# Loading the chunk rows from SyncE's DMA queue instead of GpSimd's

## The edit

`load_row` moves from GpSimd's program to SyncE's. Row 0 is issued behind the constants, row 1 behind `load_t12(1)` before the first slot, and row c + 1 behind `load_t12(c + 1)` at the end of slot c. The buffer, the semaphores and the waits are as they were.

```diff
+            def load_row(c):                      # SyncE
+                if c >= 1:
+                    sp.wait_ge(S["ysmm"], c)
+                sp.dma_start(a_row, a_in[:, 2 * c:2 * c + 2, :]).then_inc(S["row"], 16)
@@ SyncE, slot(c)
                     load_tb(c // 2 + 1)
                 if c + 1 < PAIRS:
                     load_t12(c + 1)
+                    load_row(c + 1)
@@ SyncE, before the slots
             sp.dma_start(cst[:, :], const_in).then_inc(S["const"], 16)
+            load_row(0)
             load_kt(2)
...
             load_tb(1)
             load_t12(1)
+            load_row(1)
             for c in range(1, PAIRS + 1):
                 slot(c)
@@ GpSimd
-            def load_row(c):
-                if c >= 1:
-                    pool.wait_ge(S["ysmm"], c)
-                pool.dma_start(a_row, a_in[:, 2 * c:2 * c + 2, :]).then_inc(S["row"], 16)
...
                 expert_piece_moves(c, 7, 8)
-                if c + 1 < PAIRS:
-                    load_row(c + 1)
                 expert_piece_moves(c, 8, 13)
...
             load_out_t(6)
-            load_row(0)
...
             triangle(0)
-            load_row(1)
             triangle(1)
```

## The computation

```python
def _attn_ref(q, k, v, beta):                 # batch 4, heads 8, seq 768, head_dim 48
    k_n = k / (np.linalg.norm(k, axis=-1, keepdims=True) + 1e-06)
    for t in range(S):
        y[:, :, t] = np.einsum('bhd,bhde->bhe', q[:, :, t], state)
        v_old = np.einsum('bhde,bhd->bhe', state, kt)
        state = state + bt[:, :, :, None] * np.einsum('bhd,bhe->bhde', kt, vt - v_old)

def _moe_ref(x, w_a, w_b, w_out):             # x (3072, 384), d_ff 1536
    return (x @ w_a) * (x @ w_b) @ w_out

def _moe2_ref(x, modality_id, w_gate, modality_bias, w1, w2):   # 8 experts, d_ff 1024
    logits = x @ w_gate + modality_bias[modality_id]
    e_idx = np.argmax(logits, axis=1)         # gate_w: softmax value of that expert
    for e in range(E):
        mask = e_idx == e
        h = np.maximum(x[mask] @ w1[e], 0.0)
        out[mask] = gate_w[mask, None] * (h @ w2[e])
```

## Where the time went without the edit

| | |
|---|---|
| median of 3 runs | 930.71 us (928.81 to 937.07) |
| profiled execution, its time | 936.2 us |
| its span | 934.5 us |
| TensorE matmul busy | 867.8 us (93%) |
| VectorE busy | 515.6 us (55%) |
| ScalarE busy | 264.1 us (28%) |
| GpSimd busy | 296.7 us (32%) |
| GpSimd's DMA queue | 116.03 MB, 36.6% of 16 engines |
| SyncE's DMA queue | 60.26 MB, 23.6% of 16 engines |
| row loads by GpSimd | 12 of 1792.0 KB, median 9.0 us from issue to landing |

### Its profile

How to read it: one execution, slowest core, us unless ns; L and a number is a source line. 1 busy time by engine, 2 the same in 40 slices (tenths; PEclk the granted TensorE clock), 3 DMA queues, 4 the chain that set the end, 5 groups by cost and what they waited for, 6 DMA issues and landing times.

```text
span 934.5 us, 28295 instructions
## 1 busy us (share of the span) xinstructions
PE 867.8 (93%) x12024; PEld 842.2 (90%) x12025; DVE 515.6 (55%) x1095; ACT 264.1 (28%) x448; POOL 296.7 (32%) x553
## 2 busy tenths in 40 slices
PE   3749899899999999899999999999999999999995
PEld 3738898899998999899999989999999999999995
DVE  7867776567656856477457754375639222122111
ACT  2232123223423233223323232333221222222221
POOL 4000013333544344343444344434112322322322
PEclk9999799999999999999999999999999999999999
DMA  8984138776787778876877486744544461811150
GB/s 285 377 249 113 37 124 229 217 240 204 259 192 264 227 252 244 207 253 193 260 189 257 127 286 195 262 144 170 182 140 170 145 228 53 303 48 34 51 173 30
DMA packets 153630, 177.90 MB, mean 190 GB/s; under 512 B 100624, under 2 KB 120978, under 8 KB 151985
## 3 DMA queue, kind: packets, MB, share of 16 engines
q0 software_dynamic: 33232, 116.03, 36.6%
q1 hardware_dynamic: 120288, 60.26, 23.6%
HBM read 107.57 MB, written 69.07 MB: 189 GB/s over the span
## 4 chain that ended last, share of the span: by engine, by line
PE 65%; DMA 17%; DVE 8%; issue 4%; SPq 2%; POOL 2%; ACT 1%; DVEq 0%; POOLq 0%; ACTq 0%
PE pab L731 9%; PE pab L733 8%; PE pab L732 8%; DMA work<-we_in 6%; DMA inverse_in_scratch<-work 4%; PE pto L706 4%; PE pto L708 3%; PE pto L707 3%; DMA wbuf<-expert_split_scratch 3%; PE pab L708 3%; PE pab L706 3%; PE pab L707 3%; PE px L905 2%; PE px L907 2%; PE px L906 2%
## 5 line engine op out<-in xcount | busy, mean ns | idle before, releaser
L731 PE MATMUL pab<-x_hi,wbuf 128*128 128x256 f32 x864 | 254.8, 295 | 12.4 <-DVE x_lo L1261 12.3
L732 PE MATMUL pab<-x_hi,wbuf 128*128 128x256 f32 x864 | 247.7, 287 | 0.0
L733 PE MATMUL pab<-x_lo,wbuf 128*128 128x256 f32 x864 | 247.5, 286 | 0.0
L731 PEld LDWEIGHTS pab<-x_hi,wbuf 128*128 128x128 f32 x864 | 167.4, 194 | 19.0 <-DVE x_lo L1261 15.4
L733 PEld LDWEIGHTS pab<-x_lo,wbuf 128*128 128x128 f32 x864 | 168.1, 195 | 0.0
L732 PEld LDWEIGHTS pab<-x_hi,wbuf 128*128 128x128 f32 x864 | 167.9, 194 | 0.0
L1798 POOL DMA_DIRECT2D expert_split_scratch<-work x128 | 69.3, 541 | 215.2 <-DVE work L1252 202.3
L1252 DVE TENSOR_TENSOR work<-work 128x384 fp32r<-128x384 f32 x128 | 70.9, 554 | 68.9 <-ACT work L955 68.8
L706 PE MATMUL pto<-wbuf,g_hi 128*128 128x392 f32 x288 | 100.5, 349 | 0.0
L955 ACT ACTIVATE work<-pab 128x512 f32<-128x512 f32 x72 | 43.0, 598 | 199.9 <-PE pab L733 199.2
L708 PE MATMUL pto<-wbuf,g_lo 128*128 128x392 f32 x288 | 98.1, 341 | 0.0
(11 more groups left out here) (246 smaller groups left out, 1654.2 us busy)
## 6 DMA issues: line engine op xcount, KB each, us to landing
expert_split_scratch<-work POOLq DMA_DIRECT2D x256, 192.0 KB, 3.4
work<-we_in POOLq DMA_DIRECT2D x128, 192.0 KB, 3.5
work<-a_in POOLq DMA_DIRECT2D x12, 1792.0 KB, 9.0
wbuf<-expert_split_scratch SPq DMA_DIRECT2D x32, 384.0 KB, 5.8
wbuf<-expert_split_scratch SPq DMA_DIRECT2D x16, 768.0 KB, 8.4
work<-a_in SPq DMA_DIRECT2D x12, 512.0 KB, 4.9
inverse_in_scratch<-work SPq DMA_DIRECT2D x12, 512.0 KB, 7.0
work<-a_in SPq DMA_DIRECT2D x6, 768.0 KB, 6.7
```

The costliest lines, as they stand in the source:

```text
L731: pe.matmul(to, w_hi, x_h, start=(k == 0), stop=False)
L732: pe.matmul(to, w_lo, x_h, start=False, stop=False)
L733: mm = pe.matmul(to, w_hi, x_l, start=False, stop=(k == KD - 1))
```

## Measured

The kernel now needs 0.68% less time.

| | before | changed |
|---|---|---|
| median time, 20 runs each | 932.38 us (928.54 to 939.68) | 927.87 us (923.29 to 931.82) |
| ratio | | 0.9932, 95% interval 0.9911 to 0.9953 |
| profiled execution | 936.2 us | 931.0 us |
| its span | 934.5 us | 929.3 us |
| TensorE matmul busy | 867.8 us | 863.6 us |

The kernel became 0.7% faster; 934 us had been forecast. Each ratio here is formed over all fast executions of both kernels and not from the two medians, which by themselves give 0.995. The profiled executions differ by 5.2 us.

The account below looks back on a forecast made before the run. The prediction took TensorE to bound the kernel from the first dense products on. From 930.7 us, plus 5 lost in the first slot, minus 1.5 gained at the start, it made 934 us, range 927 to 941.

Parts of the forecast that it names:

- In the steady part nothing waits for the row, so another queue there can neither give nor take much.: Later slots: issuing the row from another queue changes little; GpSimd is freed of twelve issues of 0.54 us nobody waits for.
- About 5 us are lost in the first slot.: First slot: row 1, issued behind the blocks, lands at 83 to 85 us; VectorE finishes 5 to 6 us late, delaying TensorE.
- The start gives 1.5 us.: Start: row 0 leaves at about 5 us, some 1 MB less moves before 52 us; gain 1.5 us, capped at 2.8.
- strongest way to the other side: Blocks through by 71 us, row 1 lands at about 79 us; first-slot loss 1 us, start gains 3 us: 929 us.

## Review

### Why the prediction was wrong

The forecast was 934 us, 3.5 us slower than the 930.7 us of before; the kernel became faster.

**The main cause.** The change made the kernel faster (ratio 0.9932) because rows 2 to 11 leave at another moment of their slot. A row of 1,792 KB takes 7 to 12 us to land and keeps the DMA engines busy meanwhile (0.98 of their time at 174.4 to 181.1 us of the kernel before, 0.88 at 221 to 228 us of the changed one), and each of the 65 loads of an expert piece that the eight traces show in the first 3 us behind a row took 6.8 us or more, where the median is 3.5. Before, GpSimd issued the row between two piece loads, 1.6 to 2.8 us ahead of the load of the one piece that ScalarE works on just before it splits x. That load took some 8.5 us, ScalarE stood up to 3.9 us, the split of x was late, and TensorE, which bounds the kernel, waited 10.5 us for it in the later slots. At three of those waits TensorE also ran at half clock for some 3.5 us, about 1.6 us lost each time. SyncE issues the row as soon as its buffer is free. The load that is caught is then that of the piece before, in seven of the nine slots, and TensorE's wait for the split of x is gone; waits for the last dense pair, 8.3 us, came in its place, but they are shorter and left only one stretch at half clock. With rows 2 to 11 alone moved, the ratio was 0.9949 (0.9923 to 0.9975); with rows 0 and 1 alone moved, 1.0022 (0.9990 to 1.0054).

**It is the moment, not the queue.** With the rows left in SyncE's queue but held back to about the moment at which GpSimd issued them, the gain was gone: 1.0011 (0.9981 to 1.0041), and 1.0022 (0.9994 to 1.0050) when measured again. GpSimd was as free of the rows there as in the changed kernel, and nothing else in SyncE's queue came later for the hold. A piece load 1.3 us behind a row in the other queue took 8.2 us, as long as in the same queue. Sooner is not enough by itself, though: with the row one piece sooner in GpSimd's own order, the kernel took 1.0056 of the time (1.0036 to 1.0075), and TensorE waited 15.9 us in the later slots for the last dense pair, behind a piece whose load the row stretched to 6.9 to 8.8 us in eight of the nine slots.

**"In the steady part nothing waits for the row, so another queue there can neither give nor take much."** This step, which put the steady part at nothing, is the one that failed. The first half holds: no engine waited for a row there. But the question was who waits behind the row. The forecast looked at the transfer that moves and at its reader, and not at the transfers that share its time. The profile before had the trace of it: 12.3 us of TensorE's waits for `x_lo` (VectorE's part of the split of x), and 29.9 us of ScalarE's waits for pieces of expert weights. Of TensorE's waits, 57 us in sum, 29 lie before 58 us and not 32 of 55, so a little more was left for later than the forecast had.

**"About 5 us are lost in the first slot."** The mechanism was right and the size wrong. Row 1 does stand behind the blocks, and VectorE does wait for it, 2.73 us. But with the row's own traffic gone the diagonal blocks were issued in 1.96 us and not 4.96 (1.95 to 2.24 us in the five traces with row 1 in SyncE's queue, 4.96 to 5.49 in the other three). So the row left at 71.9 us where 74 to 76 was forecast. It landed in 7.5 us where 9.0, the median of all rows, was taken; row 1 itself had landed in 7.4 us before. And the 2.00 us that VectorE's multiplication of the row took before were no measure of it. It took 0.95 us in all other slots, and 2.00 only beside an operation of GpSimd (77.47 to 78.74 us); with the row later it took 0.96. VectorE went on 0.5 us later than before. TensorE's wait for VectorE's last step there grew from 2.0 to 4.6 us all the same. The changed kernel had `x_lo` 1.62 us sooner at the slot's start (66.39 against 68.01 us), TensorE ended that wait 0.5 us later (93.15 against 92.62), so 2.1 us were lost by then, and at the slot's end `x_lo` was 0.95 us sooner again (128.65 against 129.60). So 1.5 us came back: TensorE's stretch at half clock behind 100 us lasted 3.4 us and not 6.8, worth some 1.7 us by estimate. The forecast did not have this, and that part was luck.

**"The start gives 1.5 us."** Nearly right: the products of the first state began at 60.45 us and not at 61.41, 1.0 us sooner. With rows 0 and 1 alone moved the time showed no gain, so it counts for little.

**The range.** The measured 927.87 us lies inside the stated 927 to 941 us, and near the 929 us of the forecast's strongest way to the other side (row 1 at about 79 us, a loss of 1 us, a gain of 3 us at the start). Of that way the row's arrival came true (79.4 us), but the start gave 1.0 us, and most of the gain came from slots that it left out. That the time lies so near is luck.

**The sum, in the trace.** `x_lo` leads by 0.95 us at the second slot and by 4.82 us at the end of the slots (644.16 against 648.98), so 3.9 us were won in slots 2 to 11, of 5.2 between the two spans. TensorE's waits there fell from 15.7 to 13.3 us, 2.4 us, and two stretches at half clock fewer are worth some 3.3 by estimate. That is 1.8 us more than was won, and where this went is not known.

**What stays open.** The kernel with the rows held back took 928.5 to 939.5 us, and both of its profiled executions were near the low end, with 2.4 and 2.0 us of TensorE's waits for the split of x. So that its lost gain is lost through late pieces is argued from the other traces, and was not seen. Held one piece longer, so that the row came after the load that matters in seven of nine slots, those seven showed no wait for the split of x, the other two showed 4.2 and 3.0 us, and the time was 0.9982 (0.9956 to 1.0007); this supports the mechanism slot by slot, but the time alone is not clear of 1. Why the row one piece sooner in GpSimd's order costs more than the row in SyncE's queue, although both make the same piece late in most slots, was not tried by itself.

### What to carry to other kernels

When a large transfer moves, look first at the small transfers that are issued in the microseconds behind it, in any queue, and at what in-order engine stands at their semaphore: here nobody waited for the row in the later slots, and TensorE waited 10 us on its account all the same. Place a large load by asking which small one it will make late, and what hangs on that one. A small total that repeats among the waits of the engine that bounds the kernel (here seven waits, 12.3 us) is worth following back through each engine to the transfer that began it.

### What the hardware showed that was not expected

A second queue gave small loads no way past a large one. With the row in SyncE's queue, 192 KB loads in GpSimd's queue issued in the first 3 us behind it took 6.9 to 10.7 us (40 loads in five traces); with both in GpSimd's queue, 6.8 to 9.1 us (25 in three). The Trainium skill, "DMA: Bandwidth & Descriptors", section "Issuing engines are not separate DMA queues", says that transfers started by different engines end on the same 16 DMA engines; these times agree. The same page, section "Queues, rings and completion order", says that each DMA engine takes turns between the queues and drains a whole packet, typically 9 to 17 descriptors (single pieces of a transfer), before it switches. The traces agree as far as they go: twelve rows moved 1,728 records from one queue to the other, 144 a row or nine per engine, so by estimate a row's share of an engine can be a single turn. Where a packet ends no run here shows.

VectorE's multiplication of a row's values took 0.95 us in eleven of its twelve runs in the kernel before and 2.00 us in one, where GpSimd's triangle operation (77.47 to 78.74 us) ran beside it. With rows 2 to 11 alone moved the two overlapped again, and it took 2.00 us again; in the other six traces they did not overlap, and it took 0.95 or 0.96.

In the later slots TensorE ran at half clock for some 3.5 us at waits of 2.09 to 2.96 us, in three places before and one after, but not at a wait of 2.38 us at 398 us: the same late piece costs 2 us in one slot and almost 4 in another. With rows 2 to 11 alone moved it did so at a wait of 1.88 us (379 us), and with the row one piece sooner in GpSimd's order not at one of 2.11 us (287 us), so the length of the wait alone does not decide it.
